# Attention by batch and head pair: keys read where they land, 64x64 scores, value sums on VectorE, normalisation on GpSimd

### Which function is being tuned?

```python
B, H, S, D = 2, 8, 768, 64                 # q, k, v: [B, H, S, D], fp32
block, window = 32, 16
k_sum = k.reshape(B, H, S // block, block, D).max(axis=3)
v_sum = v.reshape(B, H, S // block, block, D).mean(axis=3)
scores_l = where(|i - j| < window, q @ k.T / sqrt(D), -1e9)
scores_s = q @ k_sum.T / sqrt(D) + log(block)
a = softmax(concat([scores_l, scores_s]))  # sum + 1e-9 under the quotient
x = a @ concat([v, v_sum])                 # then laid out as [B * S, H * D] = 1536 x 512
h = x @ w_in1;  x = (h * cos(h)) @ w_out1             # d_ff 2048
h = x @ w_in2;  out = (h * tanh(softplus(h))) @ w_out2
```

### What was edited?

Units now run stage by stage, a stage being one batch and one head pair with its six groups of 128 queries (`GB` = 6, eight stages). The host lays out windows of keys and values, padded with zeros at the ends, and the DMA puts the key windows into `keys` beside room for the block maxima. GpSimd writes the maxima into that room once a stage instead of gathering keys for every unit. The scores of a unit are four products of 64 rows by 64 queries by 120 columns instead of two of 128 by 128 by 120. The sums of the values are a VectorE reduction over a transposed copy `v_t` once a stage, then a transposition on TensorE and a copy with the factor 1/32 on ScalarE. The addition of 1e-9 and the normalisation move from VectorE to GpSimd, and the copy that makes `x_hi` moves from ScalarE to VectorE. The scores have two slots of two PSUM banks where they had three of one; transposition and values each come one unit later. The tiles `q_t` need no zeros any more.

```diff
...
-    V_CHUNKS = S // P
...
+    NSTAGE = B * NP
+    PIECES = 2 * NSTAGE
+    TRANSPOSE_LAG = 3
+    VALUES_LAG = 4
+    X_LAG = 5
+    SCORE_SLOTS = 2
+    PROB_BUFS = 6
+    PROB_T_BUFS = 3
+    VALUE_SUMS_SLOT = 2
+    KEY_SUMS_SLOT = 4
+    VSUM_TURN_UNIT = 1
...
+        def s_bank(u, h):
+            return ps[:, ((7, 6), (0, 1))[u % SCORE_SLOTS][h], 0:KC]
...
+            def load_k(s):
+                if s >= 2:
+                    sp.wait_ge(scores_mm, (s - 1) * GB)
+                sp.dma_start(keys[s % 2][:, :, NS:2 * KC - NS], k_win[s // NP, s % NP]).then_inc(k_in[s % 2], 16)
+            def load_q(s):
+                if s >= 2:
+                    sp.wait_ge(scores_mm, (s - 1) * GB)
+                sp.dma_start(q_t[s % 2][:], qT[s // NP, s % NP]).then_inc(q_in[s % 2], 16)
+            def load_v_t(s):
+                if s >= 2:
+                    sp.wait_ge(vsum_done, s - 1)
+                sp.dma_start(v_t[s % 2][:], vT[s // NP, s % NP]).then_inc(vt_in[s % 2], 16)
+            def load_v_win(s):
+                if s >= 2:
+                    sp.wait_ge(o_mm, (s - 1) * GB)
                 for i in range(2):
-                    w0 = win_start(2 * (g % GB) + i)
-                    sp.dma_start(v_win[g % 2][NS:KC, i, :], v[g // GB, w0:w0 + WIN, :]).then_inc(vwin_in[g % 2], 16)
-                sp.wait_ge(vsum_sb, g // GB + 1)
+                    r0 = (1 - i) * NS
+                    sp.dma_start(v_win[s % 2][r0:r0 + WIN, i], v_windows[s // NP, s % NP, i]).then_inc(vwin_in[s % 2], 16)
+            def spread_v_sums(s):
+                sp.wait_ge(pt_sb, vsum_turn(s) + 1)
                 for i in range(2):
-                    sp.dma_start(v_win[g % 2][0:NS, i, :], vsum[g // GB][:]).then_inc(vwin_in[g % 2], 16)
+                    sp.dma_start(v_win[s % 2][i * WIN:i * WIN + NS, i],
+                                 vsum[s % 2][:].unsqueeze(1).broadcast_to([NS, GB, P])).then_inc(vwin_in[s % 2], 16)
...
+            for s in range(1, NSTAGE):
+                spread_v_sums(s)
+                if s + 1 < NSTAGE:
+                    load_k(s + 1)
+                    load_q(s + 1)
+                    load_v_t(s + 1)
+                if s < NG // 2:
+                    load_w(s)
+                if s + 1 < NSTAGE:
+                    load_v_win(s + 1)
...
-            def gather_keys(u):
...
+            def spread_key_sums(s):
+                pool.wait_ge(ksum_done, s + 1)
+                ends = keys[s % 2][:].rearrange("r g (a k) -> r g a k", k=NS)[:, :, 0:2 * KC // NS:2 * KC // NS - 1, :]
+                nc.gpsimd.tensor_scalar(ends, ksum[s % 2][:].unsqueeze(1).unsqueeze(1).broadcast_to([P, GB, 2, NS]),
                                         1.0, 0.0, ALU.mult, ALU.add).then_inc(keys_ready, 1)
+            def total_step(u):
+                pool.wait_ge(exp_done, 2 * (u + 1))
+                nc.gpsimd.tensor_scalar(rtotal[:, u % PROB_BUFS, :], total[:, u % PROB_BUFS, :], 1.0, 1e-9,
+                                        ALU.mult, ALU.add).then_inc(total_ready, 1)
+            def normalise(u):
+                pool.wait_ge(inverted, u + 1)
+                nc.gpsimd.tensor_tensor(probs[u % PROB_BUFS][:], probs[u % PROB_BUFS][:],
+                                        rtotal[:, u % PROB_BUFS, :].unsqueeze(2).broadcast_to([P, 2, KC]), ALU.mult).then_inc(normed, 1)
...
-            for u in range(1, NP):
...
+            spread_key_sums(0)
+            for i in range(NU + 1):
+                if i % GB == GB - 1 and i // GB + 1 < NSTAGE:
+                    spread_key_sums(i // GB + 1)
+                if i >= 1:
+                    normalise(i - 1)
+                if i < NU:
+                    total_step(i)
+                    if i % 8 == 3:
+                        split_in(i // 8)
+                    if i % 8 == 7:
+                        split_out(i // 8)
+            pool.wait_ge(x_lo_done, PIECES)
...
-            def sum_values(b, c):
...
             def scores(u):
-                g, p = u // NP, u % NP
...
+                s, j = u // GB, u % GB
+                if j == 0:
+                    pe.wait_ge(q_in[s % 2], 16 * (s // 2 + 1))
+                    pe.wait_ge(keys_ready, s + 1)
+                if u >= SCORE_SLOTS:
+                    pe.wait_ge(masked, 2 * (u - SCORE_SLOTS + 1))
+                for h, i in ((0, 0), (1, 1), (0, 1), (1, 0)):
+                    dims = slice(h * D, (h + 1) * D)
+                    c0 = (2 * j + i) * QB
+                    last = nc.tensor.matmul(s_bank(u, h)[i * QB:(i + 1) * QB, :], q_t[s % 2][dims, c0:c0 + QB],
+                                            keys[s % 2][dims, j, i * KC:(i + 1) * KC], start=True, stop=True)
                 last.then_inc(scores_mm, 1)
...
+            def transpose_v_sums(s):
+                pe.wait_ge(vsum_done, s + 1)
+                if s == 0:
+                    pe.wait_ge(consts, 1)
+                take_pt_bank(vsum_turn(s))
+                nc.tensor.transpose(vsum_bank(vsum_turn(s)), vsum_t[s % 2][:], ident[:]).then_inc(pt_mm, 1)
...
+                if i == 1:
+                    transpose_v_sums(0)
+                u = i - TRANSPOSE_LAG
+                if 0 <= u < NU:
+                    if u % GB == VSUM_TURN_UNIT and u // GB + 1 < NSTAGE:
+                        transpose_v_sums(u // GB + 1)
+                    transpose_probs(u)
                 if 0 <= i - VALUES_LAG < NU:
                     weigh_values(i - VALUES_LAG)
+                if i >= NU:
+                    k = 2 * (i - NU)
+                    first_product(0, k // KD, k % KD, k % KD + 2)
...
+            def copy_v_sums(s):
+                act.wait_ge(pt_mm, vsum_turn(s) + 1)
+                nc.scalar.mul(vsum[s % 2][:], vsum_bank(vsum_turn(s)), 1.0 / BLOCK).then_inc(pt_sb, 1)
...
-            def x_hi_part(g):
...
+            def sum_keys(s):
+                dve.wait_ge(k_in[s % 2], 16 * (s // 2 + 1))
+                middle = keys[s % 2][:, :, NS + REACH:NS + REACH + 2 * WIN].rearrange("r g (i w) -> r g i w", w=WIN)[:, :, :, 0:QB]
+                nc.vector.tensor_reduce(ksum[s % 2][:].rearrange("r (g i a) -> r g i a", g=GB, i=2),
+                                        middle.rearrange("r g i (a k) -> r g i a k", k=BLOCK),
                                         AX_X, ALU.max).then_inc(ksum_done, 1)
...
+            def sum_values(s):
+                dve.wait_ge(vt_in[s % 2], 16 * (s // 2 + 1))
+                nc.vector.tensor_reduce(vsum_t[s % 2][:], v_t[s % 2][:].rearrange("r (n k) -> r n k", k=BLOCK),
+                                        AX_X, ALU.add).then_inc(vsum_done, 1)
...
-            def normalise(u):
-                dve.wait_ge(inverted, u + 1)
-                nc.vector.tensor_tensor(probs[u % PROB_BUFS][:], probs[u % PROB_BUFS][:],
-                                        rtotal[:, u % PROB_BUFS, :].unsqueeze(2).broadcast_to([P, 2, KC]), ALU.mult).then_inc(normed, 1)
...
+            def x_piece(piece, u):
+                dve.wait_ge(o_mm, u + 1)
+                nc.vector.tensor_copy(x_part(x_hi, piece), o_bank(piece)).then_inc(x_hi_done, 1)
+                dve.wait_ge(x_hi_done, piece + 1)
+                nc.vector.tensor_tensor(x_part(x_lo, piece), o_bank(piece), x_part(x_hi, piece).bitcast(F32),
                                         ALU.subtract).then_inc(x_lo_done, 1)
...
+            for i in range(NU + X_LAG):
                 if i < NU:
                     mask_scores(i, 0)
-                if 0 <= i - 1 < NU:
-                    invert_step(i - 1)
-                if i < NU:
                     mask_scores(i, 1)
                 if i == 0:
-                    sum_keys(0, 2)
...
+                    sum_values(0)
+                if 1 <= i <= NU:
+                    invert_step(i - 1)
+                u = i - X_LAG
+                if u >= 0:
+                    piece, j = piece_of(u)
+                    if j == piece_width(piece) - 1:
+                        x_piece(piece, u)
+                if i < NU and i // GB + 1 < NSTAGE:
+                    if i % GB == VALUE_SUMS_SLOT:
+                        sum_values(i // GB + 1)
+                    if i % GB == KEY_SUMS_SLOT:
+                        sum_keys(i // GB + 1)
...
```

More of the change, by code:

```diff
@@ L88, in attention_ffn @@
         stage_out = [outer(f"stage_out{i}", [P, DM]) for i in range(2)]
-        x_hi = [outer(f"x_hi{t}", [P, KD, T], F32R) for t in range(NT - 1)]
-        x_lo = [outer(f"x_lo{t}", [P, KD, T], F32R) for t in range(NT - 1)]
+        x_hi = [outer(f"x_hi{t}", [P, KD, T], F32R) for t in range(NT)]
+        x_lo = [outer(f"x_lo{t}", [P, KD, T], F32R) for t in range(NT)]
         bias_halfpi = outer("bias_halfpi", [P, 1])
@@ L93, in attention_ffn @@
         ps = ctx.enter_context(nc.psum_tensor("ps", [P, 8, 512], F32))
[L96 to L99, removed]
         with ExitStack() as attn:
@@ L104, in at @@
                 return attn.enter_context(nc.sbuf_tensor(name, shape, dt))
```

(64 more changed lines are left out.)

215 lines of the change are left out of this document (76 added, 139 removed).

### Where does the old version spend its time?

The page is one execution under the profiler, slowest core; times in us unless marked ns, Lnnn a source line. Parts: engine busy times, 40 slices in busy tenths (PEclk is TensorE's granted clock), DMA queues, the critical chain, the costliest instruction groups (busy, mean ns, idle before and its releaser), DMA issues.

```text
span 657.9 us, 8805 instructions
## 1 busy us (share of the span) xinstructions
PE 621.2 (94%) x3000; PEld 488.3 (74%) x3000; DVE 505.4 (77%) x949; ACT 289.5 (44%) x617; POOL 303.1 (46%) x384
## 2 busy tenths in 40 slices
PE   5788889999999999999999959999999999999995
PEld 1545667777788888888888838888888888888884
DVE  4858886999767666678999787777777777777774
ACT  1757874333434333333333353444454444544442
POOL 3946863999522222257999942222222222222220
PEclk9989998999999999999999979999999999999998
DMA  8868661222000000013223210000010000100001
GB/s 247 219 148 237 168 178 33 79 82 81 16 1 1 0 1 0 1 32 97 81 82 95 63 33 1 0 2 0 1 65 0 1 0 1 65 0 1 0 1 64
DMA packets 42380, 35.83 MB, mean 54 GB/s; under 512 B 14880, under 2 KB 31264, under 8 KB 42336
## 3 DMA queue, kind: packets, MB, share of 16 engines
q1 hardware_dynamic: 42336, 35.27, 18.7%
HBM read 30.93 MB, written 3.15 MB: 52 GB/s over the span
## 4 chain that ended last, share of the span: by engine, by line
PE 46%; issue 24%; DVE 15%; POOL 9%; ACT 3%; DMA 2%; SPq 0%; POOLq 0%; ACTq 0%
PE ps L504 20%; POOL g_lo L383 7%; PE ps L463 7%; PE ps L465 6%; PE ps L464 6%; DVE tmp_a L731 2%; DVE tmp_b L741 2%; DVE tmp_b L739 2%; PE ps L403 2%; PE ps L419 2%; PE ps L428 2%; DVE probs L675 2%; ACT probs L540 1%; DVE g_raw L721 1%; PE ps L441 1%
## 5 line engine op out<-in xcount | busy, mean ns | idle before, releaser
L383 POOL TENSOR_TENSOR g_lo<-g_raw,g_hi 128x512 fp32r<-128x512 f32 x95 | 131.9, 1389 | 295.6 <-ACT g_hi L581 270.3
L463 PE MATMUL ps<-x_hi,win_hi 128*128 128x512 f32 x384 | 151.7, 395 | 0.0
L464 PE MATMUL ps<-x_lo,win_hi 128*128 128x512 f32 x384 | 150.9, 393 | 0.0
L465 PE MATMUL ps<-x_hi,win_lo 128*128 128x512 f32 x384 | 150.8, 393 | 0.0
L581 ACT CAST g_hi<-g_raw 128x512 fp32r<-128x512 f32 x96 | 59.6, 621 | 120.2 <-DVE g_raw L721 116.8
L620 ACT ACTIVATE tmp_a<-tmp_b,bias_two 128x512 f32<-128x512 f32 x48 | 34.8, 725 | 145.2 <-DVE tmp_b L768 145.2
L753 DVE TENSOR_SCALAR tmp_b<-tmp_b 128x512 f32<-128x512 f32 x48 | 51.6, 1074 | 59.0 <-ACT tmp_b L616 59.0
L504 PE MATMUL ps<-wout_hi,g_hi 128*128 128x512 f32 x188 | 75.9, 404 | 10.7 <-DVE x_lo L713 8.2
L463 PEld LDWEIGHTS ps<-x_hi,win_hi 128*128 128x128 f32 x384 | 72.5, 189 | 16.4
L465 PEld LDWEIGHTS ps<-x_hi,win_lo 128*128 128x128 f32 x384 | 72.4, 188 | 16.4
L464 PEld LDWEIGHTS ps<-x_lo,win_hi 128*128 128x128 f32 x384 | 72.4, 189 | 16.0
(11 more groups left out here) (71 smaller groups left out, 1044.6 us busy)
## 6 DMA issues: line engine op xcount, KB each, us to landing
stage_in<-w_in_dram SPq DMA_DIRECT2D x32, 256.0 KB, 2.7
stage_out<-w_out_dram SPq DMA_DIRECT2D x32, 256.0 KB, 2.7
v_win<-v_dram SPq DMA_DIRECT2D x24, 192.0 KB
k_t<-k_t_dram SPq DMA_DIRECT2D x8, 384.0 KB, 4.9
q_t<-q_t_dram SPq DMA_DIRECT2D x24, 128.0 KB, 3.6
v_rows<-v_dram SPq DMA_DIRECT2D x12, 256.0 KB, 5.7
out_dram<-stage_out SPq DMA_DIRECT2D x6, 256.0 KB, 2.0
out_dram<-stage_in SPq DMA_DIRECT2D x6, 256.0 KB, 2.5
```

The costliest lines, as they stand in the source:

```text
L383: nc.gpsimd.tensor_tensor(g_lo[m % 3][:], g_raw[m % 2][:], g_hi[m % 3][:].bitcast(F32), ALU.subtract).then_inc(g_lo_done, 1)
L463: nc.tensor.matmul(dst, win_hi[c][:, k, :], x_hi[t][:, k, :], start=(k == 0), stop=False)
L464: nc.tensor.matmul(dst, win_hi[c][:, k, :], x_lo[t][:, k, :], start=False, stop=False)
L465: last = nc.tensor.matmul(dst, win_lo[c][:, k, :], x_hi[t][:, k, :], start=False, stop=(k == KD - 1))
```

### How long did it take before?

| what | value |
|---|---|
| median of three runs | 657.25 us |
| the profiled execution's own time | 659.58 us |
| its span in the profile | 657.9 us |
| TensorE busy | 621.2 us, 94% |
| VectorE busy | 505.4 us, 77% |
| ScalarE busy | 289.5 us, 44% |
| GpSimd busy | 303.1 us, 46% |
| mean granted TensorE clock | 0.981 of full speed |

### Did it help?

Run time went up by 1.4%.

The kernel after takes 665.82 us (median of four, 664.93 to 667.55), the kernel before 656.74 us in the same comparison: a ratio of 1.014, 95% interval 1.010 to 1.018. It is 9.1 us slower, above the stated range of 643 to 662 us. The profiled execution took 667.55 us, its span is 665.8 us (657.9 before).

The account below looks back on a forecast made before the run. GpSimd and ScalarE were to bound attention's unit near 1.6 to 1.7 us: 48 units about 79, plus 9 us start and 8 us stage waits, ending near 96 instead of 99.5 us. Predicted 653.5 us, range 643 to 662.

Parts of the forecast that it names:

- the unit at 1.6 to 1.7 us: Attention: GpSimd busy about 1.6 us a unit and ScalarE about 1.55 bound the new unit; times 48 about 79 us.
- the whole gain forecast: End of attention: near 96 instead of 99.5 us, 3.5 us less.
- Start and waits between stages: Attention outside its units: some 9 us of start plus about 1.3 us in each of six stages, 8 us.
- the last mask, forecast near 96 us: End of attention's last unit, the point that counts: near 96 us instead of 99.5 us.
- the forecast expected no change: Behind attention's last unit, in the feed-forward layers: no change expected.
- The clock was taken as given: TensorE in attention: work priced from the old profile's rows, unit bound near 1.6 to 1.7 us; no clock change mentioned.
- The scores: TensorE's scores, 0.7 us a unit: no dearer if two products run side by side, up to 0.4 us more if not.
- Late deliveries of GpSimd: Attention: GpSimd, blocked about 2 us by each split, delivers late; unit 2.05 us, 665 us; slower overall had chance 0.26.
- the 0.7 us forecast: GpSimd in attention: normalising 240 columns takes 0.7 us, by the split's 1.46 us for 512 columns.
- The waits of the stages: Early in each stage VectorE waits for value rows queued behind keys and queries: about 1.3 us in six stages, 8 us.
- The averaging products: TensorE loses the products with the averaging matrix, 13.8 us in all, about half of which delays later units.

### Why was the prediction wrong: TensorE ran attention at its lower clock?

The main cause: after the change TensorE runs through attention at 1.2 GHz, where a unit of 128 queries costs it 1.845 us without a gap. The forecast had put the unit at 1.6 to 1.7 us. Over 48 units that is 88.6 instead of 79 us, 9.6 us more, where the whole gain forecast was 3.5 us. Start and waits between stages came to the other 14.3 us instead of the 17 us of the forecast. So the last mask, forecast near 96 us, starts at 102.9 us (98.9 before). Behind it another 3.4 us are lost up to the last write of `x_lo`, where the forecast expected no change.

**The clock was taken as given.** The forecast added up the new unit from GpSimd's and ScalarE's work and took it that TensorE's steps, priced from the old profile, would stay below it. This is the step that failed. The transpositions and the value products, whose code did not change, went from 0.37 and 0.38 us a unit to 0.61 and 0.62 us. That it is the clock is shown: with a burst of dense products put into the middle of attention the same steps behind 64x64 scores took 0.36 and 0.38 us, a unit 1.1 us, for 8 us, and went back to 0.61 us after a wait of 1.86 us.

**What the lower clock does and does not explain.** With the key sums moved forward and a third buffer for keys and queries, TensorE was busy for 79.85 of 80 us, a stage of six units took 11.22 us, and the kernel took 661.45 us, still 0.8% slower than before. Yet its last mask starts at 97.5 us, 1.4 us sooner than in the old kernel's profiled execution, which at 659.58 us was itself 2.8 us above its median. The old kernel's units took 1.92 us on average with all its waits, so 1.845 us is no loss against it: the lower clock takes away the gain. The profiles split the loss of 7.9 us in the span so: 4.0 us up to the last mask, 3.4 us at the end of attention, 0.5 us behind it. Of the first part this run removed 5.3 us, more than all of it.

**The end of attention.** From the last mask to the last `x_lo` the old kernel took 7.3 us and the new one 10.7 us. The change places eighteen feed-forward products instead of nine ahead of the last value products, and each unit's values one unit later; VectorE waits 7.47 us for them before it can start on the feed-forward layers. With scores on 128 rows the clock was up there and the same order took 7.6 us; the old order with the clock up took 5.1 us (the old kernel with 64x64 scores). So about 3 us of the 10.7 us are the clock and 2.5 us the order. This is read from traces; no run changed the order alone.

**Why the clock is down.** Two things together. Waits bring it down, the old kernel's too (it fell behind waits of 1.54 and 1.27 us near 33 us). The old mix raises it again: with only its scores changed to 64x64 products it took 655.26 us, as before, and climbed back by itself. The new mix does not. The scores of a unit overlap on four tiles of the array (0.61 us instead of 1.00 us at the lower clock), so less product work stands beside the transpositions. When the transpositions were turned into ordinary products the clock rose by itself, without a burst, and with three buffers and early key sums it stayed up for 36 us on end. When the scores of the new kernel were put back on 128 rows it rose too (0.74 to 0.84 on average from 40 to 100 us). The Trainium skill, "TensorE: Matmul & The Clock Gate", section "Part 4: PE-mode transpose", says that a transposition does not count as busy in the way a product does. The traces fit this, for the two kernels that differ in nothing else went to different levels; but two ordinary products are also more work than two transpositions (1.14 against 0.61 us at the lower clock), and no run tells kind and amount apart. A rule for how much product work is enough was not found.

**The scores.** The forecast left open whether the 64x64 products run side by side, at no cost or at up to 0.4 us a unit. They do: a unit's four, eight records, take 0.37 us at the upper clock, where the two large ones took 0.62 us (20.68 to 21.30 us in the old trace). The Trainium skill, in the same page's section "Part 3: Packing small matmuls — row/col tiling", says that different tiles overlap, and the trace agrees with it. This saving became a part of the trouble.

**GpSimd.** Late deliveries of GpSimd were named as the strongest way to a slower kernel, with a unit of 2.05 us and 665 us. The time was right by chance (665.82 us, 2.02 us a unit), the way was not: with the addition and the normalisation back on VectorE the kernel took 667.42 us, and the unit stayed at 1.85 us. GpSimd's 0.59 us for the normalisation is near the 0.7 us forecast.

**The waits of the stages.** They were put at 1.3 us in six stages, 8 us. Stages came 11.9 us apart on average (transpositions of the value sums from 29.48 to 77.09 us, four stages), 0.7 us more than TensorE's 11.22 us. Taking them away together with some of the start gave back 4.4 us, from 665.82 to 661.45 us (1.014 to 1.008 of the kernel before). The prediction saw the loads; the wait left once they were early was for the key sums, which GpSimd wrote only behind the softmax sum of the unit two before.

**What the change would be worth at the upper clock.** Less than hoped. With the transpositions as ordinary products, three buffers and early sums, 21 units ran in 36 us at the upper level, 1.71 us each, against 1.54 us in the old kernel's best stretch; VectorE waited 10.4 us of them for GpSimd's addition. With scores on 128 rows, values loaded ahead of queries and the clock mostly up, the kernel still took 666.1 us: TensorE waited 13.6 us for queries between 20 and 105 us. So the clock was the first limit, and loads and the GpSimd chain stood right behind it, which is a reason why single repairs gained nothing: three buffers alone took 665.18 us, a new load order alone 666.43 us. No run had the clock up throughout without these waits.

**What was right.** Behind the last `x_lo` almost nothing changed (551.6 us to the end of the span before, 552.2 us after).

**The averaging products.** The products with the averaging matrix, which the forecast counted as a delay of about half their 13.8 us, were worth less: with five sixths of them left out the old kernel gained 0.4%.

### What carries over to other kernels?

Before you price TensorE's work from an old profile, ask whether the new mix keeps the clock where it was: here small products that overlap, transpositions and waits went together with the lower level, and steps whose code did not change showed it first. Compare the spacing of one unchanged product between two traces. When several repairs each gain nothing, look for limits that lie next to each other, and take away two at a time. Mark where a stage ends on each engine: work that is moved ahead of the last product keeps TensorE busy and still delays the engine that waits for that product.

### What did the runs show of the hardware?

- The profile's clock column read 1.00 for 90 us at the lower level where the trace records no change of the clock ahead of 108 us; a burst at the start made it read 0.50 for the same spacing of 1.845 us a unit.
- A kernel can stay at the lower clock with TensorE busy all the time: 79.85 of 80 us, at 11.22 us a stage, did not raise it.
- Behind a wait of 1.86 us between steps the upper level was gone, in two runs with 64x64 scores. In another it lasted 19 us through waits of up to 1.5 us, and with scores on 128 rows it outlasted a wait of 1.85 us (at 57.35 us).
- Four 64x64 fp32 products of 120 columns (eight records) take 0.61 us at the lower clock when they go to four different tiles, and 1.00 us when the same two tiles come back in turn.
